# Own PSUM banks for the last chunk, and VectorE for the last pair's copies

### What is the reference?

```python
# attention: a recurrence with complex decay, per batch and head
for t in range(S):                                   # S = 768
    S_re, S_im = ar*S_re - ai*S_im + k_t v_t^T, ar*S_im + ai*S_re
    y[:, :, t] = q_t @ S_re
x = y.transpose(0, 2, 1, 3).reshape(3072, 384)
# soft mixture of 8 experts with 4 slots each
logits = x @ phi                                     # 3072 x 32
d = softmax(logits, axis=0); c = softmax(logits, axis=1)
slot_out = relu((d.T @ x) @ w1) @ w2                 # per expert
x = c @ slot_out
# second layer
out = relu(x @ w_in)**2 @ w_out                      # 384 x 2048 x 384
```

### What was edited?

The last chunk's outputs, logits and turned outputs go to banks 0, 1 and 2, and the flip of chunk 22 to bank 3. Its outputs are copied in two halves, one by ScalarE and one by VectorE. TensorE makes the outputs of chunk 23 right behind those of chunk 22, then both logits, then the weighted sums of pair 10 and both turns. VectorE copies the turned outputs of the last two chunks, and the sums of pair 10. The diff (cut):

```diff
-        et_ps = [ps[:, 6, NU * XR:NU * XR + 2 * SL]] * (NT - 1) + [ps[:, 4, 0:2 * SL]]
+        et_ps = [ps[:, 6, NU * XR:NU * XR + 2 * SL]] * (NT - 2) + [ps[:, 3, 0:2 * SL], ps[:, 4, 0:2 * SL]]
+        last_y = ps[:, 0, :].rearrange("p (u t) -> p u t", u=NU)
+        last_lgt = ps[0:SR, 1, 0:CH]
+        last_x = ps[:, 2, 0:NU * XR].rearrange("p (u r) -> p u r", u=NU)
...
@@ ScalarE: copy_y, and the order of its copies
+                if m == NT - 1:
+
+                    nc.scalar.activation(xts[0:D, m % 2], last_y[0:D], ACT.Copy).then_inc(last_y_copied, 1)
+                    return
                 nc.scalar.activation(xts[:, m % 2], y_ps, ACT.Copy).then_inc(y_copied, 1)
...
-                    if pair is not None:
+                    if pair is not None and n != NT - 1:
                         copy_sums(pair)
...
                     if n == NT - 1:
                         copy_y(n)
-                    if n == NT:
-                        copy_raw(n - 1)
+
+                    if 1 <= n < NT - 1:
+                        copy_x(n - 1)
                     if 1 <= n <= NT:
-                        copy_x(n - 1)
-                    if 1 <= n < NT:
                         copy_raw(n - 1)
...
@@ VectorE
+            def last_copy_y():
+
+                dve.wait_ge(y_done, NT)
+                dve.wait_ge(x_done, NT - 2)
+                dve.tensor_copy(xts[R1:R1 + D, (NT - 1) % 2], last_y[R1:R1 + D]).then_inc(last_y_copied, 1)
+
+            def last_copy_x(m):
+                dve.wait_ge(x_done, m + 1)
+                dve.wait_ge(sums_done, (m - NX3) // 2 + 1)
+                x = (last_x if m == NT - 1 else x_ps)[:, 0]
+                x = bass.AP(ps, x.offset, [list(x.ap[0]), [XR, NU], [R1, 2], [1, D]])
+                dve.tensor_copy(xsb[:, m % NX3, 0:DM].rearrange("p (u r e) -> p u r e", u=NU, r=2), x).then_inc(x_copied, 1)
+
+            def last_copy_sums(j):
+                dve.wait_ge(sums_done, j + 1)
+                dve.tensor_copy(sums[0:SR, :], sums_ps).then_inc(sums_copied, 1)
+
+            last_copy_y()
             running_max(NT // 2 - 1)
+            last_copy_sums(NT // 2 - 2)
+            for m in (NT - 2, NT - 1):
+                last_copy_x(m)
...
@@ TensorE: logits, turn_x, flip
-                pe.wait_ge(y_copied, m + 1)
+                if m == NT - 1:
+                    pe.wait_ge(last_y_copied, 2)
+                else:
+                    pe.wait_ge(y_copied, m + 1)
                 pe.wait_ge(s_copied, turns(min(m + 2, NT)))
-                if m:
+                if m == NT - 1:
+                    pe.wait_ge(masked, 2 * NT)
+                elif m:
                     pe.wait_ge(raw_copied, m)
...
-                if m:
+                if m == NT - 1:
+                    pe.wait_ge(masked, 2 * NT)
+                elif m:
                     pe.wait_ge(x_copied, m)
...
-                pe.wait_ge(x_copied, m // 2 * 2 + (2 if m >= NT - 4 else 3))
-                if m == NT - 1:
+                if m < NT - 2:
+                    pe.wait_ge(x_copied, m // 2 * 2 + (2 if m >= NT - 4 else 3))
+                if m == NT - 2:
+                    pe.wait_ge(masked, 2 * NT)
+                elif m == NT - 1:
                     pe.wait_ge(raw_copied, NT)
...
@@ TensorE: the order
+                if n == NT - 1:
+                    outputs(n)
                 if pair is not None:
                     flip(2 * pair + 1)
                 if n < NT and has_turn(n):
                     keep_busy(2 if full else 0)
                     next_state(n)
+                if n == NT - 1:
+
+                    logits(n - 1)
+                    logits(n)
                 if pair is not None:
                     keep_busy(1)
                     weighted_sums(pair)
-                if n == NT - 1:
-                    outputs(n)
-                if n == NT:
-                    logits(n - 1)
                 if 1 <= n <= NT:
                     keep_busy(2 if full else 1)
                     turn_x(n - 1)
-                if 1 <= n < NT:
+                if 1 <= n < NT - 1:
                     logits(n - 1)
```

More of the change, by code:

```diff
@@ L190, in program @@
         y_copied, x_done, x_copied = sem("y_copied"), sem("x_done"), sem("x_copied")
+        last_y_copied = sem("last_y_copied")
         lgt_done, raw_copied, max_ready = sem("lgt_done"), sem("raw_copied"), sem("max_ready")
@@ L461, in copy_raw @@
                     act.wait_ge(flipped, 2 * j - 2)
-                nc.scalar.activation(eb[0:SR, j % 2, m % 2 * CH:(m % 2 + 1) * CH], lgt_ps, ACT.Copy, scale=-1.0).then_inc(raw_copied, 1)
+                nc.scalar.activation(eb[0:SR, j % 2, m % 2 * CH:(m % 2 + 1) * CH], last_lgt if m == NT - 1 else lgt_ps, ACT.Copy,
+                                     scale=-1.0).then_inc(raw_copied, 1)
             def copy_x(m):
@@ L1143, in outputs @@
                 b, c = divmod(n, NC)
-                if n:
+                if 0 < n < NT - 1:
                     pe.wait_ge(y_copied, n)
@@ L1154, in outputs @@
                             h = 2 * u + r
-                            y = y_ps[R1 * r:R1 * r + D, u, :]
+                            y = (last_y if n == NT - 1 else y_ps)[R1 * r:R1 * r + D, u, :]
                             if part == 0:
@@ L1173, in logits @@
                     for g in range(0, SR, SL):
-                        last = nc.tensor.matmul(lgt_ps[g:g + SL], phs[0:XR, u, :], xts[0:XR, m % 2, u, :], start=(u == 0),
+                        last = nc.tensor.matmul((last_lgt if m == NT - 1 else lgt_ps)[g:g + SL], phs[0:XR, u, :], xts[0:XR, m % 2, u, :], start=(u == 0),
                                                 stop=(u == NU - 1))
@@ L1185, in turn_x @@
                 for u in range(NU):
-                    last = nc.tensor.transpose(x_ps[:, u, :], xts[0:XR, m % 2, u, :], ident[0:XR, 0:XR])
+                    last = nc.tensor.transpose((last_x if m == NT - 1 else x_ps)[:, u, :], xts[0:XR, m % 2, u, :], ident[0:XR, 0:XR])
                 last.then_inc(x_done, 1)
```

### Where does the old version spend its time?

How to read it: one execution, slowest core, us unless ns; L and a number is a source line. 1 busy time by engine, 2 the same in 40 slices (tenths; PEclk the granted TensorE clock), 3 DMA queues, 4 the chain that set the end, 5 groups by cost and what they waited for, 6 DMA issues and landing times.

```text
span 623.3 us, 11747 instructions
## 1 busy us (share of the span) xinstructions
PE 511.3 (82%) x4566; PEld 385.9 (62%) x4566; DVE 401.3 (64%) x660; ACT 351.6 (56%) x596; POOL 138.2 (22%) x120
## 2 busy tenths in 40 slices
PE   1000086995999959998989999999999999999997
PEld 1000045774667747776768744478888888888886
DVE  5699999999999999996542151399523333333322
ACT  5746742888477963357333421486655556565553
POOL 7000000000000000000000000166655555555553
PEclk9999997998999969999998999999999999999999
DMA  7400168574647457886996999300101001010101
GB/s 269 131 21 0 28 166 212 119 151 102 192 134 175 91 140 178 208 220 169 224 271 177 402 427 424 162 1 1 52 0 51 1 1 50 2 51 1 51 1 51
DMA packets 41319, 79.59 MB, mean 128 GB/s; under 512 B 7344, under 2 KB 28976, under 8 KB 40112
## 3 DMA queue, kind: packets, MB, share of 16 engines
q1 hardware_dynamic: 39104, 67.44, 37.7%
q10 hardware_dynamic: 2160, 11.40, 5.2%
HBM read 55.12 MB, written 4.72 MB: 96 GB/s over the span
## 4 chain that ended last, share of the span: by engine, by line
PE 64%; DVE 16%; ACT 7%; DMA 5%; issue 4%; SPq 3%; DVEq 0%; ACTq 0%
PE ps L1387 10%; PE ps L1383 10%; PE ps L1384 10%; PE ps L1117 8%; PE ps L1103 5%; DMA stk<-xout 4%; PE ps L1357 3%; SPq L265 3%; DVE tt L781 2%; DVE big L787 2%; PE ps L1160 2%; PE ps L1157 2%; PE ps L1174 2%; DVE tt L783 2%; PE ps L1277 2%
## 5 line engine op out<-in xcount | busy, mean ns | idle before, releaser
L1082 DVE TENSOR_TENSOR qs<-rs 128x512 f32<-128x512 f32 x96 | 83.0, 865 | 118.5 <-ACT rs L654 118.5
L717 POOL TENSOR_TENSOR hlo<-qs,hhi 128x512 fp32r<-128x512 f32 x96 | 126.1, 1313 | 125.1 <-DVE qs L1082 120.9
L1103 PE MATMUL ps<-ident 128*32 128x512 bf16 x274 | 79.8, 401 | 61.2 <-DVE xout L877 61.2
L1383 PE MATMUL ps<-hhi,who 128*128 128x512 f32 x285 | 110.9, 389 | 0.0
L1384 PE MATMUL ps<-hhi,wlo 128*128 128x512 f32 x285 | 110.9, 389 | 0.0
L654 ACT ACTIVATE rs<-ps 128x512 f32<-128x512 f32 x96 | 57.4, 598 | 82.2 <-PE ps L1357 82.1
L1117 PE MATMUL ps<-stk 112*128 112x224 f32 (+1 forms) x384 | 78.5, 360 | 15.0 <-DMA stk<-xout 15.0
L1117 PEld LDWEIGHTS ps<-stk 112*128 112x128 f32 x384 | 70.0, 200 | 25.9 <-DMA stk<-xout 20.5
L1387 PE MATMUL ps<-hlo,who 128*128 128x512 f32 x285 | 80.5, 391 | 0.1
L709 POOL MEMSET sinz<- 128x768 f32 x1 | 0.7, 737 | 343.2 <-PE ps L1160 343.2
L1103 PEld LDWEIGHTS ps<-ident 128*32 128x32 bf16 x274 | 22.6, 99 | 85.5 <-DVE xout L877 61.5
(11 more groups left out here) (160 smaller groups left out, 814.3 us busy)
## 6 DMA issues: line engine op xcount, KB each, us to landing
stk<-xout SPq DMA_DIRECT2D x144, 128.0 KB, 3.6
wt<-in_w SPq DMA_DIRECT2D x8, 1536.0 KB, 14.5
wt<-in_w ACTq DMA_DIRECT2D x14, 768.0 KB, 5.8
big<-in_a_all SPq DMA_DIRECT2D x12, 768.0 KB, 5.3
xq<-in_xq SPq DMA_DIRECT2D x24, 384.0 KB, 4.3
vr<-in_v_all SPq DMA_DIRECT2D x24, 192.0 KB, 4.3
out<-ost SPq DMA_DIRECT2D x5, 768.0 KB, 3.5
wins<-in_w_in SPq DMA_DIRECT2D x1, 3072.0 KB, 19.5
```

The source lines that it names most:

```text
L717: pool.tensor_tensor(hlo[:, i % NHS, :], qs[:, i % NQS, :], hhi[:, i % NHS, :].bitcast(F32), ALU.subtract).then_inc(lo_ready, 1)
L1082: dve.tensor_tensor(qs[:, i % NQS, :], rs[:, i % NQS, :], rs[:, i % NQS, :], ALU.mult).then_inc(sq_ready, 1)
L1103: nc.tensor.matmul(ps[P - SL:P, bank, :], idb[:, 0:SL], idle, start=True, stop=True)
L1383: nc.tensor.matmul(accs[k], wh[k], hi, start=(f == 0), stop=False)
```

### How fast was the old version?

| what | value |
|---|---|
| median of 3 runs | 621.17 us (620.7 to 625.23) |
| the profiled execution's own time | 625.0 us |
| its span in the profile | 623.3 us |
| TensorE matmuls busy | 511.3 us (82%) |
| VectorE busy | 401.3 us (64%) |
| ScalarE busy | 351.6 us (56%) |
| share of TensorE in the chain that ended last | 64% |
| last chunk's outputs to the experts' first matmul | 354.08 to 365.16 us |
| DMA engines busy, 385 to 390 us | 0.95 at 401 GB/s |

### What happened to the run time?

The kernel now needs 0.6% less time.

The changed kernel took 618.41 us in the median of 22 runs (616.87 to 625.35); the kernel before, timed beside it, took 623.04 us (619.77 to 628.28). The ratio is 0.994 with a 95% interval of 0.9913 to 0.9966, so the gain is 2.1 to 5.4 us. All ratios and intervals here are estimated from the fast executions (not over 1.5% above the quickest of the same kernel), the medians are over all executions, and so a ratio isn't the quotient of two medians. Timed a second time beside the kernel before, the same file gave 618.77 against 621.66 us, ratio 0.9965 (0.9931 to 0.9999).

A forecast was written before the change was run, and what follows sets the result against it. TensorE's chain from the last outputs to the expert layers was taken as the bound, its idle time paid in full; 1.44 us removed less 0.2 us for copies, about 1.2 us, gave 619.9 us, range 618.4 to 621.6.

The forecast's parts named there:

- the two waits that went: Last chunk's attention, TensorE: last logits 0.47 us behind the previous logits' copy, last two flips 0.97 us behind the exponentials.
- the price: After the last turn: VectorE's second copy of turned outputs, mostly hidden by flips and one filler, leaves 0.2 us.
- The rival: Behind the turns: VectorE's successive copies and sums hold the last weighted sums 2 us, 0.6 more than won: 621.8 us.
- the idle time: TensorE's chain from last outputs to experts: 1.44 us of idle time goes, TensorE's work stays the same.
- The limit by the weights: Expert matmuls: last weights land by about 387.8 us, used at 389.16 us, so only about 1.3 us of advance.

### Why was the prediction right, and where its sum was too small?

**The cause.** The gain is idle time of TensorE taken out of the stretch between the last chunk's scores and the experts: 15.09 us before, 12.45 us after, 2.64 us less. The pauses between its weight loads (the LDWEIGHTS rows, one in front of every matmul) fell by 2.61 us in sum (5.34 to 2.73), so they account for it. What followed took 260.18 us before and 260.14 us after. When the won time was filled with 12 filler matmuls, the kernel took 0.9994 of the time of the kernel before (0.9964 to 1.0025), which fits, though the interval is wide. 2.64 us are 0.42% of 623 us, a ratio of 0.9958, which lies in both intervals measured for the change: 0.994 (0.9913 to 0.9966) and 0.9965 (0.9931 to 0.9999). The quickest executions differ by 2.9 and 2.8 us.

**What was right.** The forecast was 619.9 us, within 618.4 to 621.6, and no change of over 1%; measured were 618.41 us. That this lies in the range, by 0.01 us, is in part luck: the forecast started from 621.17 us, the median of three executions, and the kernel before took 623.04 us in the median of 22. The medians fell by 4.6 us where 1.2 had been forecast, and the ratio forecast, 0.998, lies outside the first interval and inside the second. The mechanism was right. The forecast named the two waits that went: the last logits behind the copy of those before, and the last flips behind the exponentials. Each was shown alone. With one logits bank again, the stretch grew by 0.67 us. With the banks kept and the last logits put behind the weighted sums and the turn again, it grew by 1.09 us, and the flips waited 1.05 us for the exponentials. It also named the price, the second copy on VectorE, and put it at 0.2 us. The pause behind it was 0.36 us, but 0.19 us stood at that place already in the kernel before, so the price was 0.17 us. The rival, that VectorE's copies hold the last sums for 2 us, didn't come about.

**The step that was mis-sized: the idle time.** The sum took the two waits as 0.47 + 0.97 = 1.44 us from the rows of the matmuls and came to 1.2 us net, less than half of 2.64; the pauses that went were 2.80 us. Three things were missing:

- A wait costs more than the idle time of the matmul row. The first two waits show 0.47 and 0.97 us there and 0.71 and 1.18 us in the weight loads: the end of the last matmul lies behind its last weight load, and without a wait the next group would have begun under it. With the wait for one logits bank put back alone, the matmul row showed 0.48 us, the weight loads 0.71, and the stretch grew by 0.67 us. The Trainium skill has a reason for such a gap in "TensorE: Matmul & The Clock Gate", section "Step-by-step: what each phase is for": the drain of one matmul overlaps the fill of the next, and an isolated one can't hide it. The 0.2 us between the two rows here agrees; that the drain is what they are wasn't tested.
- A third wait was overlooked. The weighted sums of the pair before stood 0.53 us behind ScalarE's copy of flipped weights. In the new order the logits stand between. With the last logits put behind the weighted sums and the turn again, 0.24 us of it came back.
- Fewer changes from one kind of work to the next. Outputs follow outputs and logits follow logits, and two short pauses that the trace calls "issue" went: 0.18 us behind the last outputs and 0.20 us behind the last logits, 0.38 us in sum. That the order took them away is read from the rows; it wasn't tested alone.

Together 0.71 + 1.18 + 0.53 + 0.38 = 2.80 us of pauses went. VectorE's last copy added 0.17 us (0.36 in place of 0.19), and the wait for the sums' copy grew by 0.02 us (1.08 to 1.10), which leaves 2.61 us.

**VectorE's share.** The forecast held VectorE's copies for a cost only. With the sums' and the turned outputs' copies back on ScalarE the stretch was 0.56 us longer than in the change; added to the kernel before, without its banks and its order, VectorE's copies shortened it by 0.13 us. They pay beside the new order because ScalarE then has the exponentials of the last pair to do at the very time of these copies: with the copies back on ScalarE the maximum was ready at 353.95 us and the exponentials began at 354.77 us, in the change at 360.11 and 360.14 us. The three parts taken away singly (0.67, 1.09, 0.56) make 2.32 of the 2.64 us; such parts need not add up.

**The limit by the weights.** The forecast said that only about 1.3 us could be kept, since the last weights land at 387.8 us and are used at 389.16 us. That limit was wrong, in two ways. First, the 19.2 us used for it was the longest landing of eight transfers, not that of the last: the last two took 11.1 and 14.4 us from issues at 368.2 and 368.6 us, so they landed at 379.3 and 383.0 us, and the first is used at 382.40, the second at 389.16 us. The one with less room is the first. Second, the forecast took the issue as fixed. The program issues this pair when the first hidden matmuls are done, so the issue moves along with TensorE's path, and in every trace the first transfer was issued 14.2 us before TensorE had come to its use. TensorE waits for it when the landing takes longer. That such waits exist was right: with the sums' and the turned outputs' copies back on ScalarE the landing took 15.1 us and TensorE stood 0.97 us for it. In that execution the path was 5.25 us ahead of that of the kernel before, and the landing, at 378.0 us, only 1.3 us, which suggests that full queues hold part of an advance back. In the two profiled executions of the changed kernel the landings took 13.8 and 13.6 us, 0.4 and 0.6 us short of a wait. What sets the landing, 9.6 to 15.1 us in eight traces, was not tested.

**What stays open.** The first ratio, 0.994, is lower than the stretch explains (0.9958), though its interval holds it. One candidate was seen once: in the kernel before with VectorE's copies only, the granted clock stood at 0.50 behind the last flips and sums, and the experts lost 1.6 us. Before and after it was 1.00 there in the profiled executions. How often it falls in either kernel was not measured.

### What carries over to other kernels?

Price a wait of TensorE by the pause in its weight loads and not by the idle time of its matmul row, and add up all such pauses of the stretch, those named "issue" too: here the change of that sum gave the change of the stretch to within 0.06 us in every kernel measured. Count what a wait adds beyond the short pause that would stand there without it. Where a chunk is the last one, its products need not share banks with those of the chunk before: banks that an earlier stage has left let the groups stand back to back, and long groups can then be put between a result and its use. To see how far an advance carries, take the landing of the transfer that is used next, not the longest of its group, and look up what issues it: if the issue moves along with the path, compare the landing time with the time from issue to use.

### What did the runs show of the hardware?

The start of the last scores lay between 342.19 and 351.99 us in eight traces of kernels that do the same work up to there. That is about as wide as the spread of the times of one kernel. In the three latest (from 351 us on) TensorE had stood for a DMA and had then run at half clock from 330 to 335 us. The wait and two windows of the kernel after, and then one window of the kernel with a single logits bank, where the last scores came at 344.75 us:

```profile
329.93 5.55 PEld L1148 LDWEIGHTS ps<-stk 112*128 112x128 f32 x16 [4.81 <-DMA stk<-xout]
```

```profile
325.00:330.00 5.00, 0.46 (x14) 0.19 (x7) 0.42 (x1) 0.27 (x1) 0.00 (x0) 0.84 1.09 200
330.00:335.00 5.00, 5.00 (x14) 4.54 (x15) 0.69 (x1) 0.49 (x1) 0.00 (x0) 0.50 0.17 31
```

```profile
330.00:335.00 5.00, 5.00 (x126) 4.38 (x122) 2.98 (x4) 1.68 (x4) 0.00 (x0) 1.00 0.98 336
```

From 325 to 330 us TensorE was busy for 0.46, 0.79 and 1.53 us in the three latest traces, with clock 0.50 behind it, for 2.13 us in the kernel before (348.03 us), with clock 0.86, and for 4.18 to 5.00 us in the four earliest, all with clock 1.00. Waits of the scores' weight loads for the stacked operands summed to 22.6 us in the trace with the last scores at 351.47 us and to 16.9 us in that at 343.33 us. That these waits and the clock behind them set the start is what the traces suggest; it wasn't tested. The Trainium skill, "TensorE: Matmul & The Clock Gate", section "What's actually happening", says that the gate follows how busy the engine has been; the busy times and clocks of the eight traces above agree. The fall behind 2.6 busy of 4 us in the kernel before with VectorE's copies is no such case, since the kernel before kept its clock behind 2.5 busy of 4 us.
